# Half-array score products for the mixed step, one exp for it and the third step, and three differences on GpSimd

## The edit

The mixed step is computed head by head on halves of the array, each with 64 rows of keys and queries, and both heads add into the same bank. Its products are interleaved with those of the third step, and TensorE waits once, on its own semaphore, between the two heads of the mixed step. The merged step stands where the third stood; the mixed step is gone from its old place. It waits for the tanh of the first two steps, where the third waited for the first alone. ScalarE does two tanh and then one exp over both results, which lie side by side in a buffer of their own; the buffers of the other steps are three instead of five. The three differences of x for one of the three blocks (after pairs 5, 6 and 8, counted from 0) go from VectorE to GpSimd.

```diff
...
 STEPS = CH * ALL_PAIRS
-NP = 5
+
+NP = 3
...
 X_T_AFTER = {4 * c + n: (c, which) for c in range(KCH) for which, n in enumerate((1, 2, 4))}
 X_T_AFTER.update({X_SPLIT_FROM + PROD * c + 4: (c, 3) for c in range(KCH)})
 assert len(X_T_AFTER) == 4 * KCH
+
+X_T_BY_GPSIMD = [(1, which) for which in range(3)]
 
 
...
         qk_lo = sb("qk_lo", [P, 2, QK], F32R)
         v_one = sb("v_one", [P, NV, V_ONE])
         prob = sb("prob", [P, NP, 2, SEQ])
+        prob_last = sb("prob_last", [P, 3, SEQ])
         sums = sb("sums", [P, SEQ])
         inv = sb("inv", [P, SEQ])
...
 
         def score_banks(a):
             return acc[:, 2 * (a % 2):2 * (a % 2) + 2, :]
+
+        def prob_of(a):
+
+            g, c = divmod(a, CH)
+            if c < 2:
+                return prob[:, (2 * g + c) % NP, :, :]
+            return prob_last[:, 0:2, :] if c == 2 else prob_last[:, 2:3, :]
 
         def value_banks(g):
...
                 nc.gpsimd.tensor_tensor(a_lo[:, j, e, :], whole_operand(e, j), a_hi[:, j, e, :].bitcast(F32),
                                         ALU.subtract).then_inc(x_lo_done, 1)
 
+            def x_difference(e, which):
+
+                t1, b11, b12, b22, t2 = (whole_at(e, j) for j in (J_T1, J_B11, B12_AT, J_B22, T2_AT))
+                to, x, y = ((t1, b12, b11), (t2, b22, t1), (b12, b22, b12))[which]
+                pool.wait_ge(norm_done, 4 * e + (2, 3, 3)[which])
+                if which > 0:
+                    pool.wait_ge(x_t_done, 3 * e + 1)
+                nc.gpsimd.tensor_tensor(to, x, y, ALU.subtract).then_inc(x_t_done, 1)
+
             def later_difference(c, which):
 
...
                     weights_lo(LO_AT[g])
                 if g == ALL_PAIRS - 1:
                     later_difference(KCH - 1, 0)
+                if X_T_AFTER.get(g - 1) in X_T_BY_GPSIMD:
+                    x_difference(*X_T_AFTER[g - 1])
                 if x_split(g - 1) is not None:
                     x_lo(*x_split(g - 1))
...
                 pe.wait_ge(qk_split, g + 2)
                 if a >= 2:
                     pe.wait_ge(tanh_done, a - 1)
-                terms = ((qk_hi, qk_hi), (qk_hi, qk_lo), (qk_lo, qk_hi))
-                for n, (keys, queries) in enumerate(terms):
-                    if c == CH - 1:
-                        last = nc.tensor.matmul(score_banks(a)[:, 0, 0:SEQ], keys[:, g % 2, K_MIXED:QK],
-                                                queries[:, g % 2, 0:SEQ], start=(n == 0), stop=(n == 2))
-                        continue
-                    first = SEQ + c * KEYS
+                for n in range(3):
                     for h in range(2):
-                        rows = slice(h * HEAD_DIM, (h + 1) * HEAD_DIM)
-                        last = nc.tensor.matmul(score_banks(a)[:, h, 0:SEQ], keys[rows, g % 2, first:first + KEYS],
-                                                queries[rows, g % 2, 0:SEQ], start=(n == 0), stop=(n == 2))
+                        last = score_term(a, h, n, score_banks(a)[:, h, 0:SEQ], n == 0, n == 2)
                 last.then_inc(score_done, 1)
+
+            def score_term(a, h, n, to, start, stop):
+
+                g, c = divmod(a, CH)
+                keys, queries = ((qk_hi, qk_hi), (qk_hi, qk_lo), (qk_lo, qk_hi))[n]
+                rows = slice(h * HEAD_DIM, (h + 1) * HEAD_DIM)
+                first = SEQ + c * KEYS
+                return nc.tensor.matmul(to, keys[rows, g % 2, first:first + KEYS], queries[rows, g % 2, 0:SEQ],
+                                        start=start, stop=stop)
+
+            def last_scores(g):
+
+
+                a = CH * g + 2
+                pe.wait_ge(qk_split, g + 2)
+                pe.wait_ge(tanh_done, a)
+                mixed_to = score_banks(a + 1)[:, 0, 0:SEQ]
+                for n in range(3):
+                    mixed = score_term(a + 1, 1, n, mixed_to, n == 0, False)
+                    score_term(a, 0, n, score_banks(a)[:, 0, 0:SEQ], n == 0, n == 2)
+                mixed.then_inc(mixed_half, 1)
+                score_term(a, 1, 0, score_banks(a)[:, 1, 0:SEQ], True, False)
+                pe.wait_ge(mixed_half, g + 1)
+                for n in range(1, 3):
+                    score_term(a + 1, 0, n - 1, mixed_to, False, False)
+                    last = score_term(a, 1, n, score_banks(a)[:, 1, 0:SEQ], False, n == 2)
+                last.then_inc(score_done, 1)
+                score_term(a + 1, 0, 2, mixed_to, False, True).then_inc(score_done, 1)
 
 
...
                     rows = slice(half * REST, (half + 1) * REST)
                     first, n = (V_MIXED + h * HEAD_DIM, 0) if c == CH - 1 else (c * 2 * P + h * P, h)
                     last = nc.tensor.matmul(value_banks(g)[:, h, 0:SEQ], v_one[rows, g % NV, first:first + P],
-                                            prob[rows, a % NP, n, :], start=(c == 0 and not crossed),
+                                            prob_of(a)[rows, n, :], start=(c == 0 and not crossed),
                                             stop=(c == CH - 1))
                 return last
...
             for a in range(WHOLE_STEPS):
                 whole_scores(a)
             for g in range(ALL_PAIRS):
-                scores(CH * g + 2)
+                last_scores(g)
                 straight_first(g)
-                scores(CH * g + 3)
                 if g + 1 < ALL_PAIRS:
                     scores(CH * (g + 1))
...
 
         @block.scalar
         def _(act):
-            def weigh(a):
+            def tanh_of(a):
+                g, c = divmod(a, CH)
                 act.wait_ge(score_done, a + 1)
-                if a >= NP:
-                    act.wait_ge(value_done, a - NP + 1)
-                heads = slice(0, 1 if a % CH == CH - 1 else 2)
-                nc.scalar.activation(prob[:, a % NP, heads, :], score_banks(a)[:, heads, 0:SEQ], ACT.Tanh,
+                if c < 2 and 2 * g + c >= NP:
+                    before, step = divmod(2 * g + c - NP, 2)
+                    act.wait_ge(value_done, CH * before + step + 1)
+                elif c >= 2 and g > 0:
+                    act.wait_ge(value_done, CH * g)
+                heads = slice(0, 1 if c == CH - 1 else 2)
+                nc.scalar.activation(prob_of(a), score_banks(a)[:, heads, 0:SEQ], ACT.Tanh,
                                      scale=tanh_scale[:, 0:1]).then_inc(tanh_done, 1)
-                act.wait_ge(tanh_done, a + 1)
-                nc.scalar.activation(prob[:, a % NP, heads, :], prob[:, a % NP, heads, :], ACT.Exp,
-                                     scale=cap[:, 0:1]).then_inc(exp_done, 1)
+
+            def exp_of(a, probs, steps):
+                act.wait_ge(tanh_done, a + steps)
+                nc.scalar.activation(probs, probs, ACT.Exp, scale=cap[:, 0:1]).then_inc(exp_done, steps)
 
             def weights_hi(n):
...
             act.wait_ge(cap_loaded, 16)
             nc.scalar.activation(table_warm[:, :], cap[:, :], ACT.Tanh)
             act.wait_ge(scale_done, 2)
-            for a in range(STEPS):
-                weigh(a)
-                g, c = divmod(a, CH)
-                if c == 0 and g in HI_AT:
-                    weights_hi(HI_AT[g])
-                if c == 2 and x_split(g) is not None:
+            for g in range(ALL_PAIRS):
+                for c in range(2):
+                    tanh_of(CH * g + c)
+                    exp_of(CH * g + c, prob_of(CH * g + c), 1)
+                    if c == 0 and g in HI_AT:
+                        weights_hi(HI_AT[g])
+                if x_split(g) is not None:
                     operand_hi(*x_split(g))
+                tanh_of(CH * g + 2)
+                tanh_of(CH * g + 3)
+                exp_of(CH * g + 2, prob_last[:, :, :], 2)
             loaded = [(KCH * STAGES + c, n, j) for n, (c, j) in enumerate(X_AGAIN)]
             for q in range(ALL_QUADS):
...
                 if g + 2 < ALL_PAIRS:
                     prepare_qk(g + 2)
                 normalise(g)
-                if g in X_T_AFTER:
+                if g in X_T_AFTER and X_T_AFTER[g] not in X_T_BY_GPSIMD:
                     difference(*X_T_AFTER[g])
 
```

More of the change, by code:

```diff
@@ L302, in build @@
         half_done = sem("half_done")
+        mixed_half = sem("mixed_half")
         value_done = sem("value_done")
```

## The program it belongs to

```python
# q, k, v: batch 4, 12 heads, 448 positions, head dimension 64; all float32
scores = cap * np.tanh(np.matmul(q, k.transpose(0, 1, 3, 2)) / 8 / cap)
attn = np.exp(scores - max); attn = attn / sum(attn)
x = attn @ v                                     # 1792 x 768
h = np.maximum(np.maximum(x @ w1, x @ w2), x @ w3)
x = h @ w_out                                    # 768 -> 768
g = x @ w_gate                                   # 768 -> 1536
out = (g / (1 + np.exp(-g)) * (x @ w_val)) @ w2_out
```

## The kernel as it stood

| | before |
|---|---|
| time, median of 2 | 972.66 us (972.50 to 972.81) |
| the profiled execution | 972.77 us, span 971.0 us |
| TensorE busy | 964.5 us (99%) |
| VectorE busy | 717.4 us (74%) |
| ScalarE busy | 530.6 us (55%) |
| GpSimd busy | 652.4 us (67%) |
| granted clock | 1.00 of full speed |
| chain that ended last | 99% TensorE |

### Its profile

One profiled execution on the slowest core, in us unless ns is written; L12 is line 12 of the kernel. 1 busy time (PEld: TensorE's weight loads), 2 busy tenths in 40 slices (PEclk: granted clock), 3 DMA queues, 4 the chain that ended last, 5 costly groups with the idle time before them and its releaser, 6 DMA issues.

```text
span 971.0 us, 14738 instructions
## 1 busy us (share of the span) xinstructions
PE 964.5 (99%) x4956; PEld 824.7 (85%) x4956; DVE 717.4 (74%) x927; ACT 530.6 (55%) x950; POOL 652.4 (67%) x604
## 2 busy tenths in 40 slices
PE   8999999999999999999999999999999999999998
PEld 4555555579999999999999999999999999999997
DVE  5999999955765898883378886646589788238884
ACT  7999999934342555544344464434355544335540
POOL 2577779999997677656556488555487664656651
PEclk9999999999999999999999999999999999999999
DMA  8899999988565324336433985333333433643355
GB/s 259 260 300 301 290 325 303 309 277 297 167 216 171 109 81 137 107 97 197 145 109 111 327 264 162 106 107 113 98 115 98 122 107 92 204 144 108 112 155 171
DMA packets 125946, 174.20 MB, mean 179 GB/s; under 512 B 14256, under 2 KB 122800, under 8 KB 125872
## 3 DMA queue, kind: packets, MB, share of 16 engines
q1 hardware_dynamic: 125728, 173.14, 57.3%
q10 hardware_dynamic: 144, 0.11, 0.0%
HBM read 133.79 MB, written 39.42 MB: 178 GB/s over the span
## 4 chain that ended last, share of the span: by engine, by line
PE 99%; ACT 0%; DMA 0%; DVE 0%; issue 0%; DVEq 0%; ACTq 0%
PE acc L872 79%; PE acc L796 13%; PE acc L783 5%; PE acc L777 2%; DMA qk_raw<-qk_in 0%; ACT prob L925 0%; ACT prob L922 0%; PE acc L765 0%; DVE acc L1239 0%; DVE sig L1155 0%; DVE u L1246 0%; DVE sig L1250 0%; DVEq L228 0%; DVEq L1248 0%; ACTq L918 0%
## 5 line engine op out<-in xcount | busy, mean ns | idle before, releaser
L709 POOL TENSOR_TENSOR w_lo<-whole,w_hi 128x384 fp32r<-128x384 f32 x420 | 464.4, 1130 | 239.6 <-ACT w_hi L930 239.4
L872 PE MATMUL acc<-a_hi,w_hi 128*128 128x448 f32 x882 | 322.3, 365 | 0.0
L872 PE MATMUL acc<-a_hi,w_lo 128*128 128x448 f32 x882 | 322.1, 365 | 0.0
L872 PE MATMUL acc<-a_lo,w_hi 128*128 128x448 f32 x882 | 322.1, 365 | 0.0
L930 ACT ACTIVATE w_hi<-whole 128x384 fp32r<-128x384 f32 x420 | 201.6, 516 | 77.5 <-DMA whole<-w_in 41.4
L872 PEld LDWEIGHTS acc<-a_hi,w_hi 128*128 128x128 f32 x882 | 165.6, 188 | 13.9 <-issue 0.7
L872 PEld LDWEIGHTS acc<-a_hi,w_lo 128*128 128x128 f32 x882 | 165.6, 188 | 13.1
L872 PEld LDWEIGHTS acc<-a_lo,w_hi 128*128 128x128 f32 x882 | 165.6, 188 | 13.1
L943 ACT ACTIVATE b_hi<-b_whole 128x448 fp32r<-128x448 f32 x126 | 70.4, 574 | 146.5 <-DVE b_whole L1149 67.3
L796 PE MATMUL acc<-prob,v_one 64*128 64x448 f32 x672 | 138.6, 537 | 1.1 <-ACT prob L925 1.1
L872 PE MATMUL acc<-b_lo,w_hi 128*128 128x448 f32 x378 | 138.1, 365 | 0.0
(11 more groups left out here) (68 smaller groups left out, 1012.8 us busy)
## 6 DMA issues: line engine op xcount, KB each, us to landing
whole<-s_store SPq DMA_DIRECT2D x240, 192.0 KB, 2.4
whole<-w_in SPq DMA_DIRECT2D x180, 192.0 KB, 2.4
raw_w<-w_in SPq DMA_DIRECT2D x24, 768.0 KB, 6.2
s_store<-raw_w SPq DMA_DIRECT2D x24, 768.0 KB, 7.1
qk_raw<-qk_in SPq DMA_DIRECT2D x23, 480.0 KB, 5.5
part_store<-sig SPq DMA_DIRECT2D x24, 224.0 KB, 2.8
sig<-part_store SPq DMA_DIRECT2D x24, 224.0 KB, 3.5
out<-sig SPq DMA_DIRECT2D x23, 224.0 KB, 2.8
```

The source lines that it names most:

```text
L709: nc.gpsimd.tensor_tensor(w_lo[:, n % RING, :], whole[:, n % RING, :], w_hi[:, n % RING, :].bitcast(F32), ALU.subtract).then_inc(w_lo_done, 1)
L872: last = nc.tensor.matmul(bank(q, BANK_OF[i]), w[:, n % RING, cols], m[:, i, c, :], start=(i < 4 and c == 0 and t == 0), stop=(c == KCH - ...
```

## Timing with the edit

New time over old: 1.0052, so slower.

| | before | after |
|---|---|---|
| median of all runs | 972.79 us (19 runs) | 981.82 us (20 runs) |
| ratio after/before | | 1.0052, interval 1.0029 to 1.0074 |
| the profiled execution | 972.77 us, span 971.0 | 975.38 us, span 973.5 |
| attention ends in the span (first block product starts) | 201.5 us | 203.4 us |
| VectorE busy, 0 to 205 us | 186.25 us | 184.64 us |

The account below looks back on a forecast made before the run. TensorE, never idle in attention at 8.07 us for each of 24 pairs, was taken as the bound. Saving 0.11 us per pair, 2.6 us over 24, with 1.9 us reaching the end, gave 970.7 us, range 967.8 to 973.8.

Parts of the forecast that it names:

- The step by step estimate for TensorE: Attention, per pair: third, mixed and next first step fall from 2.21 to 2.10 us, 0.11 us less.
- the full-array step paid for a change of mode: Mixed score step: it and its follower cost 0.41 us over two lone steps, the price of switching to full array and back.
- are off the path: Attention: ScalarE and VectorE, though over 94% busy, do not set the pace; TensorE's 8.07 us per pair does.
- only permit the shorter period: Attention: unloading ScalarE and VectorE gains no time itself, only allows TensorE's 0.11 us per pair.
- The moved differences unload VectorE: Attention: moving differences to GpSimd lightens VectorE, which is over 94% busy; no size given.
- GpSimd's tail: End of attention: last differences end at 209.15 us, just in time; about three quarters of the gain passes, 1.9 of 2.6 us.
- The rival that the forecast named: Merged step waits for second tanh: 0.1 us miss per pair cancels the gain, 0.2 gives 975 us; no chance of its own.

Follow-up runs that it names:

- both repairs: Changed kernel with TensorE's first pause filled by four unused products and the three differences back on VectorE: ratio 1.0008, median 973.3 us.

## Review

### Why the prediction was wrong

**The main cause.** In attention all four engines were close to full (94.8 to 99.9% busy from 150 to 200 us), and the change sped up only TensorE. Its shorter order of work was then taken back at three places. In the first half of attention each merged score step waits for ScalarE's second tanh: TensorE gained 0.2 us over ten pairs instead of 1.1. In the second half TensorE's next score step waits for VectorE's split of q and k, in 12 pairs, and VectorE needs 8.06 us per pair as before (80.6 us for ten pairs, 80.7 before): TensorE gained nothing. And behind attention the sixth block product needs GpSimd's last differences, which follow VectorE's pace and had been in time by about 0.05 us: so even where TensorE did gain, the gain stopped there. Two runs show VectorE's part and GpSimd's. With VectorE relieved of half its reciprocal neither held TensorE up, and the changed kernel reached 971.9 us at best, against 973.8; the same relief did nothing to the kernel before (972.8). With the three differences put back on VectorE TensorE gained 1.05 us in the second half of attention, but then stood for GpSimd's last differences, which ended at 210.80 us instead of 209.15 in that trace; at best this kernel took 972.76 us, no better than the kernel before. ScalarE's part is read from the traces alone. What made the kernel slower than before were two side effects that were passed on in full: a late start with a fall of TensorE's clock, and the three differences on GpSimd.

**The step by step estimate for TensorE was right.** The forecast counted seven slots of 0.20 us and 0.1 us of stall for the merged score step, 1.50 us; the trace shows 1.49. It forecast 0.11 us per pair less; in the run with half of the reciprocal the pairs without an extra delay on ScalarE took 7.93 us against 8.07, 0.14 less, and the average from pair 11 to 21 was 7.97. That the full-array step paid for a change of mode fits: the page "TensorEngine Tiling (Array Packing)" of the Trainium skill, section "Key Properties", says that changing the tiling mode drains the array. The trace agrees in so far as the full-array step and its follower took 0.80 and 0.81 us where a half-array step took 0.60.

**The step that failed: ScalarE and VectorE "are off the path" and "only permit the shorter period".** The forecast had them at over 94% busy from 150 to 200 us (ScalarE 94.8%, VectorE 97.5%) and asked for a period 1.4% shorter. VectorE, with 8.06 us of work in a period of 8.07, is a bound, not a bystander. In the kernel before TensorE began its first step 0.9 us after the split it needs; after the change it started 0.05 us after the split, in every pair from 102 us on. ScalarE held up the merged step in every pair, as told below.

**"The moved differences unload VectorE" failed too.** VectorE lost 2.8 us of differences and gained 3.1 us in casts and splits, which went back to their old lengths (646 and 1,461 ns in the mean) when the differences were put back. With the three differences put back its busy time was 184.75 us against 184.64, and the kernel was 1.0 us faster. The Trainium skill, page "SBUF — State Buffer", section "Who interferes with whom", says that a cast in a two-port mode, or an operation of VectorE with two inputs in SBUF, shares a port pair with GpSimd, and that the later one blocks until the first ends. The trace agrees: a cast of 0.65 us took 1.61 while GpSimd's operations ran.

**GpSimd's tail was seen and misjudged.** The forecast let it pass on three quarters of a gain. It follows VectorE, which did not get faster: with half of the reciprocal it ended 3.3 us earlier in the kernel before and 4.9 us earlier in the changed one. In the changed kernel its last pair of differences before the sixth block product ended at 211.65 instead of 209.15 us, and from the start of that product on both kernels take 760 us. Moving only the three differences in the kernel before cost 0.8 us, although TensorE's attention ended only 0.1 us later, since this tail came 0.65 us later.

**The start was not looked at.** The merged step waits for the second tanh, so in the first pair TensorE stands for 1.93 us in one piece; before it had three pauses of 0.52, 0.20 and 0.85 us with products between them. Right after, the granted clock was 0.73 and 0.85 in two stretches of 4 us, so part of them ran at the lower level of 1.2 GHz. In 11 of 20 runs the mean clock was 0.998, and those lie at 974.75 to 975.45 us, 1.2 us above the lower group at 1.00 (973.8; two more runs at 1.00 lie at 976.6). With the pause filled by four dummy products no run of 13 had the fall, the first reciprocal came 1.8 us earlier, and the median was 973.9 instead of 975.05 us.

**The rival that the forecast named** was ScalarE: the tanh of the second step coming too late each pair, where 0.1 us per pair would cancel the gain. It came true. The merged step starts 0.11 us after that tanh in every pair, and in the run with half of the reciprocal the ten intervals in which ScalarE rounds a block of weights first are 0.14 us longer (one of them 0.47), 1.7 us over 22 intervals or 0.08 per pair. ScalarE's single exp did save its time (188.57 to 181.58 us of busy time up to 205 us), but a lower sum does not make the one tanh earlier. It is the traces that show this; no run isolates it.

**The sum.** At best, with the clock held: 973.8 us, of which 1.0 us are the differences on GpSimd; without them the changed kernel is level with the kernel before (972.76 us; 972.6 to 973.0 with both repairs in its better runs), so the new score step is worth nothing to the whole kernel, though it is in TensorE's attention. The fall of the clock adds about 1.2 us in about half of the runs. Left open: the runs at 976.6 us with the clock at 1.00, of which there is no trace (they are absent in the runs with the pause filled alone and in the kernel before), and why both repairs together still leave runs up to 976.4. One such run shows a load of q and k that came 0.87 us late and cost TensorE a wait of 1.65 us, so the lost slack is a likely reason, but not one that was isolated.

### What to carry to other kernels

Before shortening the bounding engine's work by 1%, add up the work per period of each engine that it hands over to; if one is busy to within that 1%, the gain stops there. A low sum is not enough either: look at what stands before the one result that is waited for, as ScalarE's rounding stood before the tanh. Follow also the work that must be ready when the phase ends, and ask whose pace it keeps: here a gain in TensorE's attention was lost to GpSimd's last differences. Moving elementwise work from VectorE to GpSimd is worth a look at VectorE's other instructions, not only at the moved ones: what leaves may come back as longer casts. And a reordering that is harmless in the steady state should be read once for the first round, where nothing hides a wait.

### What was not expected of the hardware

A pause of 1.9 us in a TensorE that had just begun was followed, in about half of the runs, by a stretch at half clock, while the kernel before, with three shorter pauses and products between them, had no run with a mean clock as low as 0.998. And a cast of VectorE that takes 0.65 us alone took 1.61 us beside two GpSimd operations on another tensor (x, while the cast was of q and k), so that handing VectorE's work to GpSimd left VectorE's busy time where it was.
